# Two rearrangements on TensorE: an early expert's first layer computed already turned, and a pair tile's first layer moved in front of a long jump

**Trace summary.** How to read it: one execution, slowest core, us unless ns; L and a number is a source line. 1 busy time by engine, 2 the same in 40 slices (tenths; PEclk the granted TensorE clock), 3 DMA queues, 4 the chain that set the end, 5 groups by cost and what they waited for, 6 DMA issues and landing times.

```text
span 373.9 us, 9392 instructions
## 1 busy us (share of the span) xinstructions
PE 359.7 (96%) x3353; PEld 324.7 (87%) x3353; DVE 286.5 (77%) x647; ACT 154.4 (41%) x278; POOL 136.8 (37%) x112
## 2 busy tenths in 40 slices
PE   7899999999999999999999999999999999999784
PEld 5789998999999999999999875689999999999731
DVE  7899898696899899779978968889786764676200
ACT  6547303313130331422236244277765735574110
POOL 2899791840590291100002102813332332233211
PEclk9999999999999999999999999999999999999999
DMA  7998802500611240500009256698998494739400
GB/s 222 326 316 261 275 31 76 155 22 23 195 33 42 76 150 23 189 4 21 23 4 340 86 184 253 215 360 281 384 376 303 120 350 147 204 110 357 154 22 13
DMA packets 36512, 62.86 MB, mean 168 GB/s; under 512 B 3341, under 2 KB 22579, under 8 KB 36336
## 3 DMA queue, kind: packets, MB, share of 16 engines
q1 hardware_dynamic: 34288, 56.14, 45.4%
q0 software_dynamic: 2176, 6.10, 5.1%
HBM read 57.50 MB, written 5.31 MB: 168 GB/s over the span
## 4 chain that ended last, share of the span: by engine, by line
PE 86%; DVE 9%; issue 2%; ACT 1%; DMA 1%; POOLq 0%; SPq 0%; DVEq 0%; ACTq 0%
PE bank L1115 18%; PE bank L1001 6%; PE bank L1003 6%; PE bank L1002 6%; PE bank L1435 5%; PE bank L1463 5%; PE bank L1471 4%; PE bank L1467 4%; PE bank L1442 4%; PE bank L1439 4%; PE bank L1018 3%; PE bank L1452 3%; PE bank L1359 2%; PE bank L1049 2%; PE bank L1336 2%
## 5 line engine op out<-in xcount | busy, mean ns | idle before, releaser
L1115 PE MATMUL bank<-xnT_hi,parts 128*128 128x256 f32 x432 | 64.9, 286 | 0.7 <-issue 0.3
L1826 DVE SCALAR_TENSOR_TENSOR stage<-stage 128x384 f32<-128x384 f32 x81 | 59.0, 774 | 0.5 <-DMA stage<-in_gate_rows 0.3
L1115 PEld LDWEIGHTS bank<-xnT_hi,parts 128*128 128x128 f32 x432 | 56.8, 191 | 1.6 <-ACT xnT_hi L772 0.5
L779 ACT ACTIVATE parts<-bank 128x512 fp32r<-128x512 f32 x36 | 21.4, 595 | 88.2 <-PE bank L1115 88.1
L1001 PE MATMUL bank<-parts 128*128 128x384 f32 x144 | 49.2, 342 | 0.0
L1003 PE MATMUL bank<-parts 128*128 128x384 f32 x144 | 48.2, 335 | 0.0
L1002 PE MATMUL bank<-parts 128*128 128x384 f32 x144 | 48.1, 334 | 0.0
L861 ACT ACTIVATE parts<-stage (+1 forms) x32 | 46.1, 1488 | 1.7 <-DMA stage<-in_w 1.7
L708 POOL DMA_INDIRECT out_y<-late x12 | 18.2, 1519 | 76.5 <-DVE late L2143 76.5
L2112 DVE TENSOR_TENSOR parts<-stage,parts x24 | 41.1, 1753 | 4.4 <-ACT parts L861 3.8
L1115 PE MATMUL bank<-xnT_lo,parts 128*128 128x256 f32 x216 | 37.4, 283 | 0.0
(11 more groups left out here) (302 smaller groups left out, 719.0 us busy)
## 6 DMA issues: line engine op xcount, KB each, us to landing
stage<-in_w SPq DMA_DIRECT2D x44, 768.0 KB, 7.0
stage<-in_w_ch SPq DMA_DIRECT2D x6, 768.0 KB, 9.0
arena<-in_k_t SPq DMA_DIRECT2D x12, 224.0 KB, 4.9
arena<-in_r_t SPq DMA_DIRECT2D x12, 224.0 KB, 4.1
arena<-in_v_rows SPq DMA_DIRECT2D x12, 192.0 KB, 4.8
arena<-in_k_rows SPq DMA_DIRECT2D x12, 192.0 KB, 3.9
x_rows<-stage SPq DMA_DIRECT2D x12, 192.0 KB, 1.9
arena<-in_r_rows SPq DMA_DIRECT2D x10, 192.0 KB, 3.3
```

Source lines behind the costliest of these rows:

```text
L779: act.activation(hT_hi[:, 2 * q:2 * q + 2, :].rearrange("p a t -> p (a t)"), bk[6 + q % 2][:], ACT.Relu).then_inc(h_hi_ready, 1)
L1115: mm = pe.matmul(acc, w[:, k, at], x[:, k, :], start=start and k == 0, stop=stop and k == KD - 1, skip_group_check=first and q == 0)
L1826: dve.scalar_tensor_tensor(spent[n % NSPENT], x2[t % 2], 1.0, wgr[e], ALU.mult, ALU.mult, accum_out=lg[:, t, e:e + 1]).then_inc(s_spent, 1)
```

**Old kernel.**

| | us |
|---|---|
| median of 3 runs | 375.71 |
| lowest and highest | 375.32 and 377.03 |
| the profiled execution | 375.72 |
| its span in the trace | 373.9 |

**Task.**

```python
# 1. a decaying linear attention over 8 heads of 48
y[t] = r[t] @ (state + (u * k[t]) v[t]);  state = w * state + k[t] v[t]
# 2. a dense layer, 384 -> 1536 -> 384
x = x + relu(layernorm(x) @ w_ch1) @ w_ch2
# 3. a mixture of 8 experts, 384 -> 1024 -> 384, one expert e for each token
e = argmax(logits) if the local gate says so, else the expert of the token before
out[b, s] = p[e] * (relu(x[b, s] @ w1[e]) @ w2[e])
```

**Change tried.**

1. **Early slots, first layer.** Blocks of 128 columns of W1 become the stationary weights and both token tiles together (256 columns) the moving operand. The result is already turned: for each of eight blocks `f`, 9 matmuls of 256 columns, 72 in all. Two blocks share a bank, and ACT's relu writes two of them at a time straight to where `early_out` reads them (`turned_e`). `early_turn`, `early_turned` and the semaphores `heeT_mm` and `heeT_ready` go. Blocks 0 and 1 do their two `xnT_hi` passes in front of the turning of the last x2 tile and the `xnT_lo` pass behind it.
2. **Early slots, second layer.** The second tile goes to bank 5 and no longer waits for `early_scaled(0)`. For that, the second half of slot 0's `turn_hidden`, which writes bank 5, waits for both scalings.
3. **Pair slot.** `pair_hidden(0)` is issued in the last live slot between `turn_hidden` and `rows_out_e`, and `pair_hidden(1)` behind `rows_out_e`, each inside an If in every slot from 7 on. Both are in front of the long jump.

```diff
+        def turned_e(f, n=1):
+            x = he if f < KF2 // 2 else heT_e.rearrange("p f t -> p (f t)")
+            return x[:, f % (KF2 // 2) * GT:(f % (KF2 // 2) + n) * GT]
 # ACT
-            def early_hidden(i, half):
-                act.wait_ge(hee_mm, 2 * i + half + 1)
...
-            def early_turned(i):
...
+            def early_hidden(q):
+                act.wait_ge(hee_mm, q + 1)
+                act.activation(turned_e(2 * q, 2), bk[2 + q % 2][:], ACT.Relu).then_inc(hee_ready, 1)
...
-            early_hidden(0, 0)
+            early_hidden(0)
             act.wait_ge(rt_v, RT_SHIFTED[2])
...
-            early_hidden(0, 1)
+            early_hidden(1)
             fresh_rows(2, bk[1])
-            early_turned(0)
-            early_hidden(1, 0)
+            early_hidden(2)
             round_e(0, EP)
-            early_hidden(1, 1)
+            early_hidden(3)
             round_e(0, EP + 1)
             round_e(1, 0)
-            early_turned(1)
             round_e(1, 1)
 # PE
+            def early_block(f, steps, start, stop):
+                at = f % 4 * P
+                acc = bk[2 + f // 2 % 2][:, f % 2 * GT:(f % 2 + 1) * GT]
+                for n, step in enumerate(steps):
+                    x = (xnT_hi, xnT_hi, xnT_lo)[step]
+                    w = (chosen_hi, chosen_lo, chosen_hi)[step](f // 4)
+                    for k in range(KD):
+                        mm = pe.matmul(acc, w[:, k * 512 + at:k * 512 + at + P], x[:, k, :],
+                                       start=start and n == 0 and k == 0, ...)
+                return mm
...
-            early_hidden(0, 0, range(0, 4))
+            early_first()
             turn_x2(last, 1, NT - 2, bk[7])
-            early_hidden(0, 0, range(4, 8))
+            early_first_rest()
             pe.wait_ge(rt_v, RT_EARLY_P)
             logits(last, 1, bk[1])
-            early_hidden(0, 0, range(8, PASSES))
-            early_hidden(0, 1, range(0, PASSES))
+            early_hidden(2)
+            early_hidden(3)
             turn_flags(2, (bk[1], bk[7]))
-            early_hidden(1, 0, range(0, 2))
-            early_turn(0, 0)
-            early_turn(0, 1)
-            early_hidden(1, 0, range(2, 4))
+            early_hidden(4)
+            early_hidden(5)
             pe.wait_ge(rt_v, RT_LEFT)
...
-            early_hidden(1, 0, range(4, 8))
+            early_hidden(6)
             pe.wait_ge(rt_v, RT_SLOTS)
...
-            early_hidden(1, 0, range(8, PASSES))
-            early_hidden(1, 1, range(0, 5))
+            early_hidden(7)
             pe.wait_ge(rt_v, RT_PLACE)
...
-            early_hidden(1, 1, range(5, 8))
+            early_out(0, range(0, 1))
             pe.wait_ge(rt_v, RT_PAIR)
...
-            early_hidden(1, 1, range(8, PASSES))
+            early_out(0, range(1, 2))
             pe.wait_ge(rt_v, RT_ENDED)
...
-            early_out(0, range(0, 4))
+            early_out(0, range(2, 5))
             pe.wait_ge(rt_v, RT_CARRIED)
...
-            early_out(0, range(4, KF2))
-            early_turn(1, 0)
-            early_turn(1, 1)
+            early_out(0, range(5, KF2))
...
+                    elif half:
+                        pe.wait_ge(yoe_ready, NEARLY)
...
                 when(pe, live, lambda: hidden_e(s + 1, expert[s + 1], 1))
+                when_last(live, lambda: pair_hidden(0))
...
                 rows_out_e(s, expert[s])
+                when_last(live, lambda: pair_hidden(1))
+
+            def when_last(live, step):
+                if live is False:
+                    step()
+                elif live is not None:
+                    with pe.If(live < 1):
+                        step()
...
             live_slots(pe, slot)
-            for half in range(2):
-                pair_hidden(half)
             for half in range(2):
                 pair_turn(half)
```

More of the change, by code:

```diff
@@ L53 @@
 LANE_PART = 4
-PASSES = 3 * KD
 J_EARLY = PARTS_J[1][1]
@@ L337, in build_program @@
         s_pw = [sem(f"s_pw{i}") for i in range(2 * EP)]
-        xeT_mm, xeT_ready, hee_mm, hee_ready, heeT_mm, heeT_ready, yee_mm, yoe_ready = sems(
-            "xeT_mm xeT_ready hee_mm hee_ready heeT_mm heeT_ready yee_mm yoe_ready")
+        xeT_mm, xeT_ready, hee_mm, hee_ready, yee_mm, yoe_ready = sems(
+            "xeT_mm xeT_ready hee_mm hee_ready yee_mm yoe_ready")
         block = ctx.enter_context(nc.Block())
@@ L886, in early_rows @@
                                ACT.Copy).then_inc(xeT_ready, 1)
-            def early_hidden(i, half):
-                act.wait_ge(hee_mm, 2 * i + half + 1)
-                if i and half == 0:
-                    act.wait_ge(heeT_mm, 2 * i)
-                act.activation(he[:, half * 512:(half + 1) * 512], bk[2 + half][:], ACT.Relu).then_inc(hee_ready, 1)
-            def early_turned(i):
-                for half in range(2):
[L896 to L900, removed]
+            def early_hidden(q):
+                act.wait_ge(hee_mm, q + 1)
+                act.activation(turned_e(2 * q, 2), bk[2 + q % 2][:], ACT.Relu).then_inc(hee_ready, 1)
             early_rows(0)
@@ L1317, in _ @@
                                lambda: (early_rows(1), parts_early())))
[L1319 to L1350, removed]
+            def early_block(f, steps, start, stop):
[6 more added lines that the diff above has]
+                        mm = pe.matmul(acc, w[:, k * 512 + at:k * 512 + at + P], x[:, k, :],
+                                       start=start and n == 0 and k == 0, stop=stop and n == len(steps) - 1 and k == KD - 1,
+                                       skip_group_check=f < 2)
+                return mm
@@ new lines, in early_first, with early_first_rest @@
+            def early_first():
+                pe.wait_ge(xeT_ready, NEARLY)
+                pe.wait_ge(c_hi, 1)
+                pe.wait_ge(c_lo, 1)
+                pe.wait_ge(lg_ready, NT - 1 - GATED)
+                for f in range(2):
+                    early_block(f, (0, 1), f == 0, False)
+            def early_first_rest():
+                pe.wait_ge(xeT_lo_ready, NEARLY)
+                for f in range(2):
+                    mm = early_block(f, (2,), False, True)
+                mm.then_inc(hee_mm, 1)
@@ L1352, in early_out, with early_hidden @@
+            def early_hidden(f):
+                if f % 4 == 0:
+                    pe.wait_ge(c_hi, f // 4 + 1)
+                    pe.wait_ge(c_lo, f // 4 + 1)
+                if f % 2 == 0 and f >= 4:
+                    pe.wait_ge(hee_ready, f // 2 - 1)
+                mm = early_block(f, (0, 1, 2), True, True)
+                if f % 2:
+                    mm.then_inc(hee_mm, 1)
             def early_out(i, fs):
                 for f in fs:
+                    if f % 2 == 0:
+                        pe.wait_ge(hee_ready, f // 2 + 1)
@@ L1354, in early_out @@
                     if f % 4 == 0:
-                        pe.wait_ge(heeT_ready, 2 * i + f // 4 + 1)
                         pe.wait_ge(s_early[EP + f // 4], 16)
-                    if i and f == 0:
-                        pe.wait_ge(yoe_ready, i)
-                    mm = pe.matmul(bk[6][:, 0:DM], heT_e[:, f, :], stage[:, EP * F1 + f * DM:EP * F1 + (f + 1) * DM],
+                    mm = pe.matmul(bk[6 - i][:, 0:DM], turned_e(f)[:, i * P:(i + 1) * P], stage[:, EP * F1 + f * DM:EP * F1 + (f + 1) * DM],
@@ L1532, in pair_out @@
                 mm.then_inc(pair_ye_mm, 1)
-            early_out(1, range(0, 4))
+            early_out(1, range(0, 5))
             turn_rows(0)
-            early_out(1, range(4, KF2))
+            early_out(1, range(5, KF2))
             hidden_e(0, 0, 0)
@@ L2076, in early_scaled @@
                 dve.wait_ge(yee_mm, i + 1)
-                dve.tensor_scalar(yo[i], bk[6][:, 0:DM], p_slot_e[:, i:i + 1], None, ALU.mult).then_inc(yoe_ready, 1)
+                dve.tensor_scalar(yo[i], bk[6 - i][:, 0:DM], p_slot_e[:, i:i + 1], None, ALU.mult).then_inc(yoe_ready, 1)
             early_scaled(0)
```

3 lines of the change are left out of this document (1 added, 2 removed).

**Outcome.**

| | before | after |
|---|---|---|
| median, runs of this comparison | 376.37 (375.32 to 379.03, 4 runs) | 371.71 (370.67 to 371.75, 4 runs) |
| the profiled execution, its span | 375.72, 373.9 | 371.72, 369.9 |

The two traces differ by 4.0 us in the span. At slot 10's `rows_out_e` the trace after is 1.0 us ahead; the other 3.0 come behind it.

A forecast was written before the change was run, and what follows sets the result against it. The prediction took PE to bound the kernel, with 86% of the chain of waits. From 375.72 us it took 3.0 at the end and 1.0 in the early slots, giving 371.7 us, range 370.0 to 373.6.

The forecast's parts named there:

- The end, -3.0: Last slot: splitting pair_hidden around rows_out_e closes PE's holes of 0.73 and 2.27 us, saving 3.0 us.
- more than 3 was the sign: Last slot: the long jump should begin more than 3 us before the second pair half ends.
- rival 3: Last slot: the long jump stays visible, only 0.73 and 1.0 us are saved, giving 374.0 us; chance 0.10.
- rival 5: Slots 7 to 10: each skip of a pair body stalls like the long jump, 10.7 us, giving 382.4; chance 0.05.
- The median of the runs is 375.71, so nothing is added: Whole kernel: the profiled 375.72 us matches the runs' median, so the span's saving needs no correction; 0 us.
- PE earlier at slot 0, -2.25: Early slots: PE's own work reaches slot 0 earlier by 0.3 + 0.65 + 1.29 = 2.25 us.
- the 0.3 us of `RT_TAKE`: Early routing: shorter matmul pieces between routing steps bring RT_TAKE about 0.3 us earlier.
- The 1.29: Early slots: removing the second eight transposes, with their wait for ACT, saves PE 1.29 us.
- The gather and (1, 2), -0.35: Before slot 0: load (1, 2), issued after the third gather, and ACT's copy behind it come 0.35 us earlier.
- The early gain, -1.0: Early slots: of PE's 2.25 us only 1.0 is kept, limited by ACT's copies and DVE's lo parts.
- Rivals 1 and 2: Early slots: gain kept whole, 370.5 us, chance 0.15; or lost whole in ACT's wait, 372.7 us, chance 0.17.
- rival 1: Early slots: the third gather lands earlier, the whole 2.25 us is kept, giving 370.5 us; chance 0.15.

The follow-up runs named there:

- e12: Changed kernel with both halves of pair_hidden behind rows_out_e, still ahead of the long jump; median 373.07 us, ratio 0.9886 to the kernel before.
- e11: Changed kernel with only pair_hidden's first half ahead of the long jump, the second behind it again; median 376.90 us, ratio 0.9993 to the kernel before.
- e6: Changed kernel plus 221 never-executed PE instructions in the last slot's body, moving the long jump's target; median 375.53 us, ratio 0.9967 to the kernel before.
- e7: Changed kernel with the second early output back in the first one's bank, waiting for DVE's scaling; median 371.64 us, ratio 0.9857 to the kernel before.
- e2: Kernel before with only the early slots changed, the pair slot still behind the jump; median 376.77 us, ratio 0.9987 to the kernel before.
- e4: Changed kernel run again without an edit; median 372.07 us, ratio 0.9848 to the kernel before.
- e10: Changed kernel without SP's wait for the third gather ahead of load (1, 2); median 370.78 us, ratio 0.9839 to the kernel before.
- e8: Kernel before run once more, unedited, for its trace; 375.36 us in one run.
- e9: Kernel before plus 80 never-executed PE instructions in the last slot's body, moving the jump's target; median 377.89 us, ratio 1.0009 to the kernel before.
- e3: Changed kernel with ACT's rounding of load (1, 2) moved behind slot 0's copies; median 371.57 us, ratio 0.9846 to the kernel before.
- e5: Kernel before with only the pair slot moved, plus 20 never-executed PE instructions moving the jump's target; median 372.63 us, ratio 0.9878 to the kernel before.
- e1: Kernel before with only the pair slot moved, early slots unchanged; median 375.79 us, ratio 0.9955 to the kernel before.

**Why the prediction was right, point by point.**

- **The end, -3.0: right, for a reason that had one condition more.** Both holes closed (0.73 and 2.27). e12 puts 0.62 us on the first half's place in front of `rows_out_e`; e11 puts 0.53 on the second half as cover, so most of the 2.27 is covered by the first half alone, which moves the array back by 2 us. The issue of the second half took 1.94 us (351.75 to 353.69), inside the 1.5 to 3.1, and with the 1.0 us of the early part added back the jump begins at 354.7, inside the 354.0 to 355.6 and before the 355.1 that it needed; it began 3.8 us before the end of the second half, where more than 3 was the sign. What the step did not have is the target: a cover of 3.55 us for the jump is not enough where the block behind the target has to be fetched too. In the changed kernel it lay far enough by luck; with 221 more instructions that are never run (e6) it did not, and rival 3's 374.0 was passed on the wrong side, at 375.5. The page of the Trainium skill named under rival 5 was weighed against the skips only, and bore on the end.
- **Rival 5, the skips: out.** At most 366 ns each, and no idle time behind them.
- **"The median of the runs is 375.71, so nothing is added": right by the sample.** Two of the three runs shown (375.32 and 375.71) lie at the group of higher clock, and so does the profiled one (0.998). Of the 51 runs behind the experiments, 31 have the lower clock. The changed kernel loses that stretch together with the hole, which is worth about 1.7 x 31 / 51 = 1.0 us on the mean, up to 1.7 on a median that falls into the larger group, and was in no term. That is why the medians part by 4.7 to 5.5 us while the two traces part by 4.0, and why a saving in the span could not be read as one in the median here.
- **PE earlier at slot 0, -2.25: 2.19, or 2.07 from the end of stage 2.** The first layer's 0.121 us is 0.119. Of its parts, the 0.3 us of `RT_TAKE` was mis-sized: the last routing products come 0.15 earlier (229.08 to 228.93), 0.11 of which stage 2 had brought. The pieces between routing steps did shrink, to 1.26 + 1.26 + 0.84 = 3.36 for 3.62, but those ahead of them did not come out even: `RT_LEFT` is 0.1 later, with a wait of 0.2 us for DVE's `xnT_lo` among the first products. The 1.29 hangs on the second bank, to which the prediction gave no share: with the transposes gone, DVE's scaling would be 1.16 us late (e7).
- **The gather and (1, 2), -0.35: the term that the forecast hung on, and not borne out.** In the two first traces the issue moved by 1.42 (240.54 to 239.12) and ACT's rounding by 0.62, since the load took 5.8 us to land where it had taken 5.0. From the end of stage 2, the rounding starts at 33.6 to 34.3 in the five traces with the early part of before and at 33.0 to 34.5 in the seven with SP's wait and ACT's order as changed: its mean moves by 0.1 us (34.06 to 33.97), and it scatters by 1.5.
- **The early gain, -1.0: 0.9 in the first trace, 0.1 to 1.8 in the others** (e2, e4, e6, e11, e12; mean of these with the first 0.7). Rivals 1 and 2 were thus not other mechanisms but the ends of this scatter, and that the first trace lay at 0.9, and the sum so near the measured time, is luck. The sign that was named, PE's wait in front of `rows_out_e(0)`, was there with 0.68 us for about 1. That (1, 2) is the limit is shown by e10, where rival 1's whole gain appears. DVE's lo parts in slot 1 cost 0.23, as the limit of 1.0 us had it.

What stays open: why the landing of (1, 2) scatters. Part of it is the third gather, which took 5.7 to 7.0 us from issue to landing in the five traces with the early part of before and 5.5 to 6.2 in the others. A packet of 16 KB of instructions lies in that time only in those five, but in e8 and e9 the gather was no slower for it (5.9 and 5.7), so a link is not shown; and it says nothing on the 4.7 to 6.2 us that the load itself took.

**What to carry to other kernels.**

Before a jump is priced or hidden, ask what lies behind its target: where a block of instructions ended 7 to 13 instructions after it, a second fetch stopped PE for 1.9 to 2.3 us here, and code that never runs moved that. A hole in PE's work can cost more than itself when products follow it: with holes of about 2 us, part of the runs here did these products at half clock, for another 1.7 us. Read the granted clock of every run, not the median alone. When two parts of a change do not add up, suspect what both move without meaning to, such as the place of code, before an interaction of the work.

**What the runs showed of the hardware.**

- Jumps of PE's sequencer to a far target took 3.31 (e3) to 3.91 us (e5), skips of one body 0.2 to 0.37 us.
- Behind a far jump the next packet of 16 KB began 0.7 to 1.2 us after the jump's end in all traces (0.76 in e1, 0.72 in e11, 1.2 in e6, 0.74 in the changed kernel). Where PE stopped for it (e1, e6, e11), it went on 2.4 to 2.9 us after that.
- The granted clock fell to 1.2 GHz while PE was at work again behind idle stretches of 2.49 us in e9 and of 0.53 and 2.27 us in e11, for 3.41 us in both. Behind holes of 1.88 to 2.32 us in five other traces (e6, e1, e8, before, e2) it did not fall while PE was at work.
